# A rational activation's denominator from two reads of PSUM instead of one read and a product

## The edit

The term |b0||h| is now made by ScalarE's Abs with a scale, and |b1|h^2 by Square with the root of |b1| as scale, both from PSUM; the two are added where the factor was multiplied. The operation in SBUF is gone. The semaphore `h_read`, on which the first Horner step waits, is raised behind the Square (in block 1 from pair 2 on behind the step of P, which now stands behind both). The root is made once: a Sqrt on ScalarE, and five small operations on VectorE that polish it, ahead of VectorE's first splits of `m`.

```diff
+            nc.scalar.activation(roots[:, 1:2], abs_b[:, 1:2], ACT.Sqrt).then_inc(root_taken, 1)
...
+            def q_terms(pair, n, h, x=slice(0, 2)):
+
+                linear, squared = of_pair(ab, pair)[:, x, :], of_pair(vb_of(pair, n), pair)[:, x, :]
+                nc.scalar.activation(linear, h, ACT.Abs, scale=abs_b[:, 0:1])
+                return nc.scalar.activation(squared, h, ACT.Square, scale=root_b)
...
                         if is_block(i, 1) and j >= 2:
-                            if not first_gate:
+                            act.wait_ge(g_ready, now - 1)
+                            if first_gate:
+                                nc.scalar.activation(vb_of(now, n), h, ACT.Square, scale=root_b)
+                            else:
                                 wait_count(act, quad_ready, now)
-                                nc.scalar.activation(ab, h, ACT.Abs)
-                            act.wait_ge(g_ready, now - 1)
+                                q_terms(now, n, h)
                             nc.scalar.activation(poly[n], h, ACT.Identity, scale=neg_a[:, 3:4],
                                                  bias=neg_a[:, 2:3]).then_inc(h_read, 1)
...
                             wait_count(act, quad_ready, now)
-                            nc.scalar.activation(of_block(ab, i), of_block(h, i), ACT.Abs).then_inc(h_read, 1)
+                            q_terms(now, n, of_block(h, i)).then_inc(h_read, 1)
...
-                    if now is not None and not ahead:
-                        act.wait_ge(h_read, now + 1)
-                        nc.scalar.activation(of_pair(vb_of(now, n), now), of_pair(ab, now), ACT.Identity, scale=abs_b[:, 1:2],
-                                             bias=abs_b[:, 0:1]).then_inc(vb_ready, 1)
...
+            dve.wait_ge(root_taken, 1)
+            link(nc.vector.tensor_scalar(roots[:, 2:3], roots[:, 1:2], 2.0, 1.0e-30, ALU.mult, ALU.add))
+            link(nc.vector.reciprocal(roots[:, 2:3], roots[:, 2:3]))
+            link(nc.vector.scalar_tensor_tensor(out=roots[:, 3:4], in0=roots[:, 1:2], scalar=roots[:, 1:2],
+                                                in1=abs_b[:, 1:2], op0=ALU.mult, op1=ALU.subtract))
+            link(nc.vector.tensor_tensor(roots[:, 3:4], roots[:, 3:4], roots[:, 2:3], ALU.mult))
+            nc.vector.tensor_tensor(root_b, roots[:, 1:2], roots[:, 3:4], ALU.subtract).then_inc(root_ready, 1)
             for n in range(M_FIRST):
                 split_m(M_SPLITS[n])
...
-                        dve.wait_ge(vb_ready, now + 1)
                         wait_count(dve, e2_ready, now + (-1))
                         nc.vector.tensor_tensor(of_pair(quad[n], now), of_pair(vb_of(now, n), now), of_pair(ab, now),
-                                                ALU.mult).then_inc(quad_ready, 1)
+                                                ALU.add).then_inc(quad_ready, 1)
```

More of the change, by code:

```diff
@@ L171, in attention_rational_gated_kernel @@
         abs_b = sb("abs_b", [P, 2])
+        roots = sb("roots", [P, 4])
+        root_b = roots[:, 0:1]
         small = sb("small", [P, 16])
@@ L215, in attention_rational_gated_kernel @@
         v_loaded, v_hi_ready, v_lo_ready = sem("v_loaded"), sem("v_hi_ready"), sem("v_lo_ready")
-        h_done, h_read, vb_ready = sem("h_done"), sem("h_read"), sem("vb_ready")
+        h_done, h_read = sem("h_done"), sem("h_read")
+        root_taken, root_ready = sem("root_taken"), sem("root_ready")
         h_half, h_half_read, half_horner1 = sem("h_half"), sem("h_half_read"), sem("half_horner1")
@@ L461, in pool_quad @@
             def pool_quad(pair):
-                pool.wait_ge(vb_ready, pair + 1)
+                pool.wait_ge(h_read, pair + 1)
                 wait_count(pool, g_ready, pair - 1)
-                nc.gpsimd.tensor_tensor(quad[pair % 2], vb_of(pair, pair % 2), ab, ALU.mult).then_inc(quad_ready, 1)
+                nc.gpsimd.tensor_tensor(quad[pair % 2], vb_of(pair, pair % 2), ab, ALU.add).then_inc(quad_ready, 1)
             def cast_gated(m, tile):
@@ L664, in second_h @@
                 act.wait_ge(quad_ready, PAIRS + 1)
-                nc.scalar.activation(ab, hidden_of(1, 1), ACT.Abs).then_inc(h_read, 1)
-                act.wait_ge(h_read, PAIRS + 2)
-                nc.scalar.activation(vb_of(PAIRS + 1, 1), ab, ACT.Identity, scale=abs_b[:, 1:2],
-                                     bias=abs_b[:, 0:1]).then_inc(vb_ready, 1)
+                q_terms(PAIRS + 1, 1, hidden_of(1, 1)).then_inc(h_read, 1)
             def first_slot(j):
@@ L673, in first_slot @@
                 if j == 0:
+                    act.wait_ge(root_ready, 1)
                     for x, done, read in ((0, h_half, h_half_read), (1, h_done, h_read)):
@@ L677, in first_slot @@
                                              bias=neg_a[:, 2:3])
-                        nc.scalar.activation(ab[:, x, :], h[:, x, :], ACT.Abs).then_inc(read, 1)
+                        q_terms(0, 0, h[:, x:x + 1, :], slice(x, x + 1)).then_inc(read, 1)
                 else:
@@ L683, in first_slot @@
                     act.wait_ge(quad_ready, j)
[L684 to L687, removed]
+                    q_terms(j, j % 2, h).then_inc(h_read, 1)
                 for n_m in M_AT[j] if j < len(M_AT) else ():
@@ L719, in step @@
                         act.wait_ge(quad_ready, PAIRS + 2)
-                        nc.scalar.activation(ab, hidden_of(1, 2), ACT.Abs)
+                        nc.scalar.activation(ab, hidden_of(1, 2), ACT.Abs, scale=abs_b[:, 0:1])
                     if now is not None and not ahead:
@@ L916, in first_quad @@
             def first_quad(pair):
-                dve.wait_ge(vb_ready, pair + 1)
-                nc.vector.tensor_tensor(quad[pair % 2], vb_of(pair, pair % 2), ab, ALU.mult).then_inc(quad_ready, 1)
+                dve.wait_ge(h_read, pair + 1)
+                nc.vector.tensor_tensor(quad[pair % 2], vb_of(pair, pair % 2), ab, ALU.add).then_inc(quad_ready, 1)
             def first_seeded(pair):
```

## The computation

```python
# attention over channels: q, k, v are (6016, 256); a is 256 x 256
s = kn.T @ qn / tau; a = softmax(s); x = v @ a
# rational layer, d_ff 2048
h = x @ w_in
P = a[0] + a[1]*h + a[2]*h**2 + a[3]*h**3
Q = 1.0 + abs(b[0])*abs(h) + abs(b[1])*h**2
x = (P / (Q + 1e-6)) @ w_out
# gated layer, d_ff 1536
gate = 1 / (1 + exp(-(x @ w_gate))); val = x @ w_val
out = (gate * val) @ w_out2
```

## Where the time went without the edit

| what | us |
|---|---|
| measured, median of 3 | 1165.78 |
| the profiled execution | 1165.89 |
| its span | 1163.8 |
| TensorE busy | 1158.3 (100%) |
| VectorE busy | 1016.9 (87%) |
| ScalarE busy | 829.5 (71%) |
| GpSimd busy | 267.5 (23%) |
| TensorE share of the chain that ended last | 97% |

### Profiler output for the unedited kernel

How to read it: one execution, slowest core, us unless ns; L and a number is a source line. 1 busy time by engine, 2 the same in 40 slices (tenths; PEclk the granted TensorE clock), 3 DMA queues, 4 the chain that set the end, 5 groups by cost and what they waited for, 6 DMA issues and landing times.

```text
span 1163.8 us, 14670 instructions
## 1 busy us (share of the span) xinstructions
PE 1158.3 (100%) x5124; PEld 957.1 (82%) x5124; DVE 1016.9 (87%) x1035; ACT 829.5 (71%) x967; POOL 267.5 (23%) x145
## 2 busy tenths in 40 slices
PE   9999999999999999999999999999999999999999
PEld 8866787888888888888888888888888888888898
DVE  7789998988989998998999898898898999888733
ACT  6899886776866766776777686677676777667532
POOL 0545352121212221221212121222121122121100
PEclk9999999999999999999999999999999999999999
DMA  9754351000000000000000000000000000000000
GB/s 361 264 126 110 57 97 28 19 1 19 0 18 18 0 18 18 0 18 0 18 18 0 18 18 0 18 18 0 18 0 18 14 0 18 0 1 19 1 19 14
DMA packets 19392, 40.71 MB, mean 35 GB/s; under 512 B 1574, under 2 KB 8742, under 8 KB 19366
## 3 DMA queue, kind: packets, MB, share of 16 engines
q1 hardware_dynamic: 11430, 28.58, 6.7%
q0 software_dynamic: 7072, 11.01, 4.7%
q10 hardware_dynamic: 864, 0.79, 0.2%
HBM read 31.59 MB, written 6.16 MB: 32 GB/s over the span
## 4 chain that ended last, share of the span: by engine, by line
PE 97%; DVE 1%; ACT 1%; issue 0%; DMA 0%; POOL 0%; POOLq 0%; DVEq 0%; ACTq 0%
PE ps L1057 18%; PE ps L1058 18%; PE ps L1059 18%; PE ps L1180 7%; PE ps L1179 7%; PE ps L1178 7%; PE ps L1237 5%; PE ps L1239 5%; PE ps L1238 5%; PE ps L1097 4%; PE ps L1192 2%; PE ps L1071 1%; DMA ys<-work 0%; PE ps L1088 0%; DVE work L973 0%
## 5 line engine op out<-in xcount | busy, mean ns | idle before, releaser
L512 POOL TENSOR_TENSOR g_parts<-work,g_parts 128x1024 fp32r<-128x1024 f32 (+1 forms) x88 | 208.6, 2371 | 768.2 <-ACT g_parts L745 754.3
L733 ACT ACTIVATE work<-ps,neg_a 128x1024 f32<-128x1024 f32 (+1 forms) x81 | 96.2, 1187 | 131.8 <-PE ps L1059 83.1
L1057 PE MATMUL ps<-v_hi,m_hi 128*128 128x512 f32 (+1 forms) x384 | 151.9, 396 | 0.4 <-DVE work L1011 0.3
L1058 PE MATMUL ps<-v_lo,m_hi 128*128 128x512 f32 (+1 forms) x384 | 147.9, 385 | 0.0
L1059 PE MATMUL ps<-v_hi,m_lo 128*128 128x512 f32 (+1 forms) x384 | 147.9, 385 | 0.0
L877 DVE TENSOR_TENSOR work<-work,ps 128x512 f32<-128x512 f32 (+1 forms) x144 | 96.7, 671 | 55.6 <-PE ps L1059 43.6
L1005 DVE TENSOR_TENSOR work<-work,ps 128x1024 f32<-128x1024 f32 (+1 forms) x88 | 105.0, 1193 | 39.8 <-ACT work L736 39.1
L1178 PE MATMUL ps<-g_parts,w_hi 128*128 128x512 f32 (+1 forms) x352 | 135.5, 385 | 0.2 <-POOL g_parts L512 0.2
L1180 PE MATMUL ps<-g_parts,w_lo 128*128 128x512 f32 (+1 forms) x352 | 135.4, 385 | 0.0
L1179 PE MATMUL ps<-g_parts,w_hi 128*128 128x512 f32 (+1 forms) x352 | 135.4, 385 | 0.0
L634 ACT ACTIVATE ys<-work 128x512 fp32r<-128x512 f32 (+1 forms) x137 | 85.0, 620 | 56.6 <-PE ps L1239 55.0
(11 more groups left out here) (160 smaller groups left out, 2521.9 us busy)
## 6 DMA issues: line engine op xcount, KB each, us to landing
out<-o_sb SPq DMA_DIRECT2D x11, 512.0 KB, 2.6
v_raw<-in_v SPq DMA_DIRECT2D x10, 512.0 KB, 3.5
kq<-in_k SPq DMA_DIRECT2D x9, 512.0 KB, 12.7
kq<-in_q SPq DMA_DIRECT2D x9, 512.0 KB, 14.7
ys<-work POOLq DMA_DIRECT2D x10, 256.0 KB, 3.3
before<-in_moe_w_out SPq DMA_DIRECT2D x4, 512.0 KB, 14.8
before<-in_moe_w_in SPq DMA_DIRECT2D x8, 256.0 KB, 8.2
w_hi<-in_moe_w_out POOLq DMA_DIRECT2D x3, 512.0 KB, 4.6
```

What stands on the lines that cost most here:

```text
L512: nc.gpsimd.tensor_tensor(of_pair(g_lo[n], old), of_pair(g[n], old), as_f32(of_pair(g_hi[n], old)), ALU.subtract).then_inc(g_lo_ready, 1)
L1057: nc.tensor.matmul(dst, l_hi, r_hi, start=(begins and n == 0), stop=False)
L1058: nc.tensor.matmul(dst, l_hi, r_lo, start=False, stop=False)
```

## Measured

The kernel now needs 3.1% more time.

The changed kernel takes 1202.40 us (median of 5, 1202.11 to 1202.49) against 1165.78 us before: 36.6 us or 3.1% slower, ratio 1.0314 with a 95% interval of 1.0303 to 1.0325. The forecast, 1176 us with a range of 1168 to 1182, had the sign and not the size.

A forecast was written before the change was run, and what follows sets the result against it. The prediction took TensorE to bound the kernel; about 6 us over ten blocks, 3 in block 1 and 2 at the start summed to 11 us, about 1176.8. It predicted 1176 us, range 1168 to 1182.

The forecast's parts named there:

- TensorE bounds the kernel: Whole kernel: TensorE has 97% of the last chain, so ScalarE's work counts only where it makes TensorE wait.
- the 0.94 us of slack: Block 2, two short slots: time between the second Horner step's end (212.20 us) and TensorE's next pair (213.14).
- ten blocks lose 4 to 9 us, say 6: Ten blocks like block 2: TensorE waits some 0.4 us, the sigmoid perhaps 0.5 us more; together 4 to 9 us.
- a guess of 0.5 us for the sigmoid: Blocks like block 2: the gate's sigmoid, behind in ScalarE's queue, may cost another 0.5 us.
- the long slots have room: Long slots: room for the extra pass ahead of the first Horner step; little where two short slots follow each other.
- block 1 loses about 3 us: Block 1: no slack, Abs and Square both stand between the quotient and the step of P, about 3 us in all.
- the five operations of the root cost 0.9 us: Start: five small operations come ahead of the splits of m, for which a matmul waits; an estimated 0.9 us.
- the longer first chain: Start: the lengthened first chain adds as much as the five small operations (0.9 us); 2 us for both.
- Abs and Square from PSUM take 1.02 us a pass: ScalarE, each pair: one pass over SBUF lost, one over PSUM gained, about 1.02 us by the row for |h|.
- The counter-case: Not slower: long slots absorb every delay, only the start shows, 1167 us; chances 0.04 faster, 0.13 within 0.2%.

## Afterwards

### Why the prediction was wrong

The measured outcome, 36.6 us slower, has two causes, and both are shown. The main one is the place of the Square in ScalarE's queue. With the Square made from |b0||h| in SBUF behind the gate's sigmoid, out of the passes ahead of the first Horner step's release and of that sigmoid, the kernel took 1173.3 us instead of 1202.4: the order costs 29.1 us. The other is the polish of the root. With its three last small operations given one input stream from SBUF each instead of two, the kernel took 1196.4: they cost 6.0 us. With both repairs it took 1166.8, against 1165.8 before.

- **That TensorE bounds the kernel, and only what makes it wait counts: right, but read as more room than there was.** After the change TensorE holds 55% of the last chain instead of 97%, with no more work on ScalarE (826.4 us busy against 829.5). The engine that was close behind in the kernel before was VectorE, busy for 90 to 92% of the time from 300 to 1060 us.

- **That in block 2, between two short slots, the first Horner step comes some 1.3 to 1.4 us late and uses up the 0.94 us of slack before TensorE's next pair: right, near enough.** In the changed kernel three passes of ScalarE put 3.34 us between the quotient's end and the first Horner step (3.2 forecast). The step comes 1.16 us late against its pair's own products, and TensorE loses 0.28 us at this place in block 2 and 0.37 in the blocks behind it (0.4 forecast).

- **That ten blocks lose 4 to 9 us, say 6: this step failed, and it is the largest term.** Nine blocks, 2 to 10, lost 2.35 us each, 21.2 us. The sum priced one place, with a guess of 0.5 us for the sigmoid. The starts of TensorE's products show four places in each of these blocks: 0.34 us between pairs 1 and 2, 0.37 between 2 and 3, 0.69 between 3 and 4, and 0.96 between the last pair and the next block. TensorE's recorded waits in block 5 are 0.21 us for the second Horner step at the second place, 0.26 for the sigmoid at the third, and 0.35 at the last for VectorE's product of gate and value; at the first none is recorded. ScalarE's passes and VectorE's steps form a loop: quotient, step of P, Abs, Square, Horner, gate times value, Horner, sum, Newton, quotient. That a delay is handed on around this loop where short slots follow each other is argued from the order of the instructions, not tested by itself. The forecast said that the long slots have room; the largest loss, 0.96 us, stands in the last pair's slot, the longest of the block (17.68 us before).

- **The reason in the runs: it is neither the late release alone nor the late sigmoid alone.** With the first Horner step released before the Square and the sigmoid left behind it, the kernel took 1201.4 us, and in a slot of block 5 VectorE waited 0.89 us for the sigmoid. With the sigmoid ahead of the Square and the release left behind it, the kernel took 1217.2, and in the same slot VectorE waited 0.90 us for the release. From the start of the step of P to the end of the second Horner step this slot took 5.76 us before, 6.55 in the changed kernel and 6.74 with either of the two. VectorE needs both in this slot and takes its queue in order, so the pass is paid whichever is served first. With the Square behind both, where the pass over SBUF stood before the change, the slot takes 5.76 us and a block 92.48, as before. Why the order with the sigmoid first is 14.8 us worse than the changed kernel stays open.

- **That block 1 loses about 3 us: too little, 6.7 measured.** There both Abs and Square stand between the quotient and the step of P, as the forecast said, but it summed only the Horner chain. TensorE's longest single wait for another engine there is for the sigmoid (1.69 us), and a wait for a transfer at the end of the block grew from 0.74 to 1.70 us. With the Square made from SBUF behind the sigmoid, block 1 lost under 0.1 us.

- **That at the start the five operations of the root cost 0.9 us and the longer first chain as much: wrong, 8.7 us.** About 0.7 of it is left with both repairs and is the five operations at their own time, as forecast; 2.0 us is the Square's place in block 0 (2.7 with the polish alone repaired, 0.7 with both). The remaining 6.0 us the forecast had put at nothing: the three last operations waited for GpSimd. The estimate took the durations of small operations in the trace, 0.15 to 0.17 us, without looking at where their inputs lie. The neighbours with 0.15 to 0.16 us that combine two tensors (as in the negated maximum) have one of them in PSUM. The three new ones with two inputs in SBUF took 1.01, 2.26 and 2.26 us, each to within 0.02 us of the end of GpSimd's running operation. With GpSimd held back they took 0.22, 0.16 and 0.16; written as tensor by scalars, 0.27, 0.21 and 0.21 while GpSimd ran. The Trainium skill says so on its page "SBUF — State Buffer", section "Who interferes with whom": a VectorE instruction with two SBUF inputs contends with a GpSimd instruction that reads SBUF, and the later one is blocked. The trace agrees, by these times.

- **A cost that the forecast didn't have: the clock.** After TensorE's wait of 5.61 us at the start the granted clock from 52 to 70 us was 0.81, and the first products came every 0.43 us, the level of 1.2 GHz, instead of every 0.23. Some seven of them make about 7 x 0.2 = 1.4 us, an estimate from these rows, and it is a part of the 6.0 us. With the polish repaired the wait was 0.79 us and the clock stayed at 1.00.

- **That Abs and Square from PSUM take 1.02 us a pass: slightly low.** They take 1.107 and 1.115 us, about 0.09 more than the Abs before, whose scale was not read per partition. The Trainium skill's page "ScalarE: Activation LUTs", section "What ACT_TABLE_LOAD costs", gives about 93 ns for such an operand, and the rows agree: 1.107 - 1.016 = 0.091 us.

- **The counter-case, that long slots absorb all and only the start shows (1167 us), did not come.** With the Square behind the sigmoid, so that only the start shows, the kernel took 1173.3 us.

### What to carry to other kernels

Where two engines hand work back and forth in order, count one engine's passes ahead of everything that the other waits for in a slot, and follow the delay through a whole period, not through one slack. A pass that moves ahead of two hand-overs is not repaired by serving one of them first. Small operations on a critical start are priced by where their inputs lie and what runs beside them, not by their size.

### What the runs showed of the hardware that was not expected

A chain of one-element VectorE operations with two SBUF inputs advanced by one operation for each 2.3 us operation of GpSimd: two of 2.26 us, where 0.16 us is their own time. The block goes both ways: where full-size operations met, one of VectorE's took 3.34 us instead of 1.23, and one of GpSimd's 3.36 instead of 2.35. Holding GpSimd back until the root was ready moved the collision by 13 us and left the time as it was (1202.84 us, a single run).
